# Pooled attention with routed experts on one core: k loaded once into 64 partitions, q in one load, and the first two heads' preparation spread over three engines

**Profile.** How to read it: one execution, slowest core, us unless ns; L and a number is a source line. 1 busy time by engine, 2 the same in 40 slices (tenths; PEclk the granted TensorE clock), 3 DMA queues, 4 the chain that set the end, 5 groups by cost and what they waited for, 6 DMA issues and landing times. The chain is left out here.

```text
span 863.3 us, 14404 instructions
## 1 busy us (share of the span) xinstructions
PE 835.5 (97%) x5390; PEld 535.7 (62%) x5391; DVE 468.2 (54%) x668; ACT 398.2 (46%) x570; POOL 336.1 (39%) x326
## 2 busy tenths in 40 slices
PE   5899999999999999999999998999999999999995
PEld 4687787887887878878788774543333333333331
DVE  4577577675676766867867554632232332422322
ACT  1566565665655655655656551233223223232230
POOL 6663573473374365366357401021122122221211
PEclk7899999999999999999999998999999999999999
DMA  9623524534433467344762105667615374001100
GB/s 216 169 62 98 145 62 104 139 72 115 118 104 97 108 70 153 97 104 103 195 160 97 36 9 185 243 223 247 232 40 171 111 264 164 24 32 31 36 24 18
DMA packets 55368, 100.93 MB, mean 117 GB/s; under 512 B 28629, under 2 KB 28629, under 8 KB 55320
## 3 DMA queue, kind: packets, MB, share of 16 engines
q1 hardware_dynamic: 51752, 90.03, 38.7%
q0 software_dynamic: 3568, 10.23, 3.7%
HBM read 90.78 MB, written 9.99 MB: 117 GB/s over the span
## 5 line engine op out<-in xcount | busy, mean ns | idle before, releaser
L840 DVE TENSOR_REDUCE negmax<-psum 128x1 f32<-128x1152 f32 x144 | 195.4, 1358 | 100.6 <-PE psum L518 79.1
L658 ACT ACTIVATE probs<-psum,negmax 128x1152 f32<-128x1152 f32 x128 | 156.7, 1224 | 71.8 <-DVE negmax L840 67.6
L518 PE MATMUL psum<-kstack,qstack 128*128 128x384 f32 x768 | 171.0, 359 | 9.2 <-DVE kstack L407 5.7
L543 PE MATMUL psum<-ident,probs 128*128 128x128 f32 x1152 | 160.2, 275 | 3.2 <-ACT probs L658 2.8
L543 PEld LDWEIGHTS psum<-ident,probs 128*128 128x128 f32 x1152 | 134.0, 142 | 15.6 <-issue 6.2
L518 PEld LDWEIGHTS psum<-kstack,qstack 128*128 128x128 f32 x768 | 132.2, 194 | 16.8 <-ACT probs L658 10.9
L1316 PE MATMUL psum<-wbuf,shared 128*64 x288 | 129.0, 601 | 3.8 <-DVE second L1508 3.8
L1318 PE MATMUL psum<-second,shared 128*64 128x512 f32 x288 | 129.0, 601 | 0.0
L1297 PE MATMUL psum<-wbuf,xgT 128*64 x288 | 127.4, 595 | 0.3 <-issue 0.3
L1299 PE MATMUL psum<-second,xgT 128*64 128x512 f32 x288 | 127.4, 595 | 0.0
L653 ACT ACTIVATE pT<-psum 128x512 f32<-128x512 f32 x160 | 95.3, 595 | 68.5 <-PE psum L543 66.8
(11 more groups left out here) (239 smaller groups left out, 980.3 us busy)
## 6 DMA issues: line engine op xcount, KB each, us to landing
wbuf<-in_w SPq DMA_DIRECT2D x64, 512.0 KB, 4.6
qraw<-in_q_t SPq DMA_DIRECT2D x64, 288.0 KB, 5.0
kraw<-in_k_t SPq DMA_DIRECT2D x64, 288.0 KB, 6.0
vraw<-in_v_t SPq DMA_DIRECT2D x16, 576.0 KB, 5.6
x_rows<-x_out SPq DMA_DIRECT2D x32, 128.0 KB
second<-in_w SPq DMA_DIRECT2D x8, 512.0 KB, 7.9
x_rows<-x_out SPq DMA_DIRECT2D x32, 16.0 KB
e_rows<-early_rows SPq DMA_DIRECT2D x4, 72.0 KB, 5.6
```

Source lines behind the costliest of these rows:

```text
L518: last = nc.tensor.matmul(dst[:, third, 0:THIRD], qstack[p % 2][:, part, tile_cols(side, i)], kstack[p % 2][:, side, third * THIRD:(third ...
L543: last = nc.tensor.transpose(dst[:, i * P:(i + 1) * P], probs[side][:, i, c * P:(c + 1) * P], ident[:])
L658: nc.scalar.activation(probs[side][:, i, :].rearrange("p (a b) -> p a b", a=3), slot(f, i)[:, :, 0:THIRD], ACT.Exp, bias=negmax[:, p % 2, ...
L840: nc.vector.tensor_reduce(negmax[:, p % 2, col:col + 1], slot(f, i)[:, :, 0:THIRD], AX.XY, ALU.max, negate=True).then_inc(max_ready, 1)
```

**Old kernel.**

| | us |
|---|---|
| median of 3 runs | 866.05 (865.8 to 866.7) |
| the profiled execution's own time | 865.11 |
| its span, first to last instruction | 863.3 |
| attention's last matmul ends | 526.9 |
| TensorE busy | 835.5 (97% of the span) |
| DVE / ACT / POOL busy | 468.2 / 398.2 / 336.1 |
| mean granted TensorE clock | 0.986 of full |

**Task.**

```python
# q, k, v: (4, 8, 1152, 64) float32; attention output x has 576 pooled queries
q_pool = q.reshape(B, H, S // 2, 2, D).mean(axis=3)
scores = scale * np.matmul(q_pool, k.transpose(0, 1, 3, 2))
scores = scores - np.max(scores, axis=-1, keepdims=True)
attn = np.exp(scores)
attn = attn / (np.sum(attn, axis=-1, keepdims=True) + 1e-09)
attn_out = np.matmul(attn, v)
# then, token by token, a gate picks one expert of 8 (it may keep the
# previous token's) and out = p[e] * (relu(x @ w1[e]) @ w2[e])
```

**Patch.**

- `kraw` has 64 partitions, and k comes in one DMA of 64 partitions instead of two. `round_k` writes partitions 0 to 63 of kstack, and `rest_k` reads partitions 0 to 63 of kraw and kstack and writes partitions 64 to 127.
- q is laid out twice in DRAM and comes in one DMA of 128 partitions instead of two of 64. The gates too.
- Pair 0 is prepared by three engines. DVE does the q split of side 0 and the remainder of its k. ACT rounds both k (an activation Copy, new, ahead of its main loop). POOL does the q split of side 1 and the remainder of its k, then the row numbers.
- The semaphores of side 0 and side 1 are separate; SP waits for them as before.
- `WARM_UP` is 34 instead of 24.

```diff
-WARM_UP = 24
+WARM_UP = 34
-    kraw = sb("kraw", [P, 2, SEQ])
+    kraw = sb("kraw", [DH, 2, SEQ])
...
         def load_q(p, side):
-            for half in range(2):
-                sp.dma_start(qraw[half * DH:(half + 1) * DH, side].rearrange("p f t -> p (f t)"),
-                             q_t[p, side]).then_inc(q_loaded[side], 16)
+            sp.dma_start(qraw[:, side].rearrange("p f t -> p (f t)"), q_t[p, side]).then_inc(q_loaded[side], 16)
         def load_k(p, side):
-            for half in range(2):
-                sp.dma_start(kraw[half * DH:(half + 1) * DH, side], k_t[p, side]).then_inc(k_loaded[side], 16)
+            sp.dma_start(kraw[:, side], k_t[p, side]).then_inc(k_loaded[side], 16)
...
-        for half in range(2):
-            sp.dma_start(gates_raw[half * DH:(half + 1) * DH], gates).then_inc(gates_loaded, 16)
+        sp.dma_start(gates_raw[:], gates).then_inc(gates_loaded, 16)
         load_v(0)
         for side in range(2):
-            sp.wait_ge(first_q, side + 1)
+            sp.wait_ge(first_q[side], 1)
             load_q(1, side)
-            sp.wait_ge(first_k, side + 1)
+            sp.wait_ge(first_k[side], 1)
             load_k(1, side)
...
     def round_k(unit, buf, side):
-        return unit.tensor_scalar(kstack[buf][:, side], kraw[:, side], 1.0, 1.0, ALU.mult, ALU.mult)
+        return unit.tensor_scalar(kstack[buf][0:DH, side], kraw[:, side], 1.0, 1.0, ALU.mult, ALU.mult)
     def rest_k(unit, buf, side):
-        return unit.tensor_tensor(kstack[buf][DH:P, side], kraw[DH:P, side], kstack[buf][DH:P, side].bitcast(F32), ALU.subtract)
+        return unit.tensor_tensor(kstack[buf][DH:P, side], kraw[:, side], kstack[buf][0:DH, side].bitcast(F32), ALU.subtract)
...
     # GpSimd
-        for side in range(2):
-            split_q(0, side).then_inc(first_q, 1)
+        split_q(0, 1).then_inc(first_q[1], 1)
+        pool.wait_ge(first_q[1], 1)
+        pool.wait_ge(first_k_round[1], 1)
+        rest_k(nc.gpsimd, 0, 1).then_inc(first_k[1], 1)
+        pool.wait_ge(first_k[1], 1)
...
     # ScalarE
+        for side in range(2):
+            act.wait_ge(k_loaded[side], 16)
+            nc.scalar.activation(kstack[0][0:DH, side], kraw[:, side], ACT.Copy).then_inc(first_k_round[side], 1)
...
     # VectorE
         projection_identity()
-        for side in range(2):
-            dve.wait_ge(k_loaded[side], 32)
-            round_k(nc.vector, 0, side).then_inc(first_k_step, 1)
-            dve.wait_ge(first_k_step, side + 1)
-            rest_k(nc.vector, 0, side).then_inc(first_k, 1)
+        dve.wait_ge(q_loaded[0], 16)
+        add_q(nc.vector, 0).then_inc(first_q_step, 1)
+        dve.wait_ge(first_q_step, 1)
+        scale_q(nc.vector, 0, 0).then_inc(first_q_step, 1)
+        dve.wait_ge(first_q_step, 2)
+        rest_q(nc.vector, 0, 0).then_inc(first_q[0], 1)
+        dve.wait_ge(first_k_round[0], 1)
+        rest_k(nc.vector, 0, 0).then_inc(first_k[0], 1)
...
-    return q_t, k_t, v_t, gates
+    return _np.concatenate([q_t, q_t], axis=2), k_t, v_t, _np.concatenate([gates, gates], axis=0)
```

More of the change, by code:

```diff
@@ L191, in attention @@
     q_step, k_step = sem("q_step"), sem("k_step")
-    first_q, first_k, first_k_step = sem("first_q"), sem("first_k"), sem("first_k_step")
+    first_q, first_k = [sem("first_q0"), sem("first_q1")], [sem("first_k0"), sem("first_k1")]
+    first_q_step, first_k_round = sem("first_q_step"), [sem("first_k_round0"), sem("first_k_round1")]
     q_split, k_split = sem("q_split"), sem("k_split")
@@ L392, in add_q @@
     def add_q(unit, side):
-        unit.tensor_tensor(qsum[:, side, 0], qraw[:, side, 0], qraw[:, side, 1], ALU.add).then_inc(q_step, 1)
+        return unit.tensor_tensor(qsum[:, side, 0], qraw[:, side, 0], qraw[:, side, 1], ALU.add)
     def scale_q(unit, buf, side):
         unit.tensor_scalar(qsum[:, side, 1], qsum[:, side, 0], SCORE_SCALE, 1.0, ALU.mult, ALU.mult)
-        unit.tensor_scalar(qstack[buf][:, 0, q_cols(side)], qsum[:, side, 0], SCORE_SCALE, 1.0, ALU.mult, ALU.mult).then_inc(q_step, 1)
+        return unit.tensor_scalar(qstack[buf][:, 0, q_cols(side)], qsum[:, side, 0], SCORE_SCALE, 1.0, ALU.mult, ALU.mult)
     def rest_q(unit, buf, side):
@@ L412, in split_q @@
         def split_q(p, side):
-            n = 2 * p + side
-            pool.wait_ge(q_loaded[side], 32 * (p + 1))
-            add_q(nc.gpsimd, side)
+            n = 2 * p + side - 1
+            pool.wait_ge(q_loaded[side], 16 * (p + 1))
+            add_q(nc.gpsimd, side).then_inc(q_step, 1)
             pool.wait_ge(q_step, 2 * n + 1)
-            scale_q(nc.gpsimd, p % 2, side)
+            scale_q(nc.gpsimd, p % 2, side).then_inc(q_step, 1)
             pool.wait_ge(q_step, 2 * n + 2)
@@ L451, in split @@
             split_q(p, side).then_inc(q_split, 1)
-            pool.wait_ge(k_loaded[side], 32 * (p + 1))
+            pool.wait_ge(k_loaded[side], 16 * (p + 1))
             round_k(nc.gpsimd, p % 2, side).then_inc(k_step, 1)
@@ L510, in score @@
                 if p == 0:
-                    pe.wait_ge(first_q, side + 1)
-                    pe.wait_ge(first_k, side + 1)
+                    pe.wait_ge(first_q[side], 1)
+                    pe.wait_ge(first_k[side], 1)
                 else:
@@ L753, in projection_gates @@
         def projection_gates():
-            dve.wait_ge(gates_loaded, 32)
+            dve.wait_ge(gates_loaded, 16)
             for half in range(2):
```

**Effect.** The edit saved 0.73% of the run time.

The changed kernel took 860.55 us in the median of 9 runs (855.77 to 861.83), the kernel before 866.13 beside it: a ratio of 0.9927, 95% interval 0.9908 to 0.9945. So it gains 0.7 to 0.9%, 5.6 and 8.8 us.

The account below looks back on a forecast made before the run. TensorE's own work bounds the long middle of attention, so the first 26 us decide: 3.25 + 2.2 + 0.66 + 1.1 = 7.2 us earlier, 866.05 - 7.2 = 858.9 us, range 857.0 to 862.3 (the forecast's own 858.0 to 859.9).

Parts of the forecast that it names:

- The loads: Pair 0's loads: q in 1.59 us instead of 2.58; landings at 5.1, 6.4, 8.0 and 9.3.
- The lock-out of DVE and POOL: Pair 0's split: DVE and POOL operations lock each other out; DVE's k remainder alone takes 1.2 us, until 8.85.
- The first score: Start of attention: TensorE's first score at 8.95 us instead of 12.20, 3.25 earlier.
- rival 2: First score late, by q no faster in one load or POOL's add in front: gain near 6.0, 860.0 us; chance 0.20.
- DVE's order, 2.2 us: Phase 0: without side 1's k split on DVE, tile 0's maximum follows its score, 2.2 us earlier still.
- ACT's second rounding: Pair 0, k of side 1: ACT rounds it from 9.3 to 10.5, before its first exponential is due.
- The clock, 0.66 + 1.1: Phase 0 at full clock: six score matmuls save 0.66 us, tile 2's score to phase 1's first transpose 1.1.
- The signs it named: Wrong if q lands at 6.1, DVE's L407 exceeds 1.3, first scores run at 0.50, or TensorE waits for POOL.
- Rival 5: Slower: rest_k crossing partition halves on POOL could set the pace, up to 910 us; chance 0.04.
- Rival 4: No change: side 1, now POOL's alone, takes the place of the wait, ready at 26.3 instead of 15.9; chance 0.04.
- rivals 1 and 2: Rival 1: clock stays at half in phase 0, gain 5.4, 860.6 us, chance 0.20; rival 2 has its own line.
- rival 3: Head of phase 1: the half-clock stretch after the first transposes falls away too, 1.7 us more, 857.2; chance 0.07.

Follow-up runs that it names:

- e2: The kernel before with the changed loads alone (q and gates in one load, k in one of 64 partitions, remainder across halves): 862.90 against 866.96 us, ratio 0.9954.
- e3: The changed kernel with 24 warm-up transposes instead of 34: 858.58 us against 866.96 for the kernel before, ratio 0.9909.
- g4: The changed kernel run again, unedited, on another occasion: 857.24 us against 866.06 for the kernel before, ratio 0.9909.
- h3: The kernel before with the changed loads alone, plus spare transposes in TensorE's gaps: 856.07 us against 858.44 for the kernel before with spare transposes.
- h4: The changed kernel plus spare transposes in TensorE's gaps: 853.26 us against 858.44 for the kernel before with spare transposes.
- e4: The changed kernel with k too laid out twice and loaded in one DMA of 128 partitions: 858.11 us against 866.96 for the kernel before, ratio 0.9896.
- g3: The kernel before with DVE taking the maxima of tiles 0 and 1 ahead of side 1's k split: 863.01 against 866.06 us, ratio 0.9962.
- g1: e4 plus spare transposes in TensorE's two gaps of phase 0: 856.66 us against 866.06 for the kernel before, ratio 0.9881.
- g2: g1 plus spare transposes between attention and experts and ahead of the last second-layer matmuls: 852.09 us, ratio 0.9841 to the kernel before.
- e1: The changed kernel with the old loads of q and k, so the three-engine split alone: 866.18 us against 866.96 for the kernel before, ratio 0.9986.
- h1: The kernel before with nothing changed but spare transposes in TensorE's gaps: 858.44 us, ratio 0.9902 to the kernel before.

**Why the prediction was right, point by point.**

- **What bounds it.** Right. TensorE waited 0.1 us between 40 and 500 us before and after; the gain arose ahead of 26 us, and the middle only passed it on, but for the stops near 320 us that single executions have.
- **The loads.** q of side 0 in 1.6 us and landing at 5.1: it landed at 4.2 to 4.7 in all profiles with the single load, 1.4 to 1.9 earlier than before where 1.0 was forecast. k at 6.4: 5.96 to 6.12 in four profiles of the single load (e2, e3, g4, h3), but 7.33 and 6.89 in the changed kernel's first and in h4. q of side 1 at 8.0 was wrong: 9.3 to 10.0. The sum priced each load by its own rate. This is the term that was mis-sized. Measured, a 128-partition load queued behind one of 64 partitions does not run at 372: k, q and k between q0's landing and k1's took 6.8 us in g4 (1.3 + 1.6 + 1.3 = 4.2 forecast), and 4.3 in e4, where every load has 128 partitions. For q the miss was covered by POOL's slack: side 1 was ready at 17.0 in g4 (15.9 forecast) and its score started at 19.11, 2.1 us of cover instead of 3.6. For k it was not, below.
- **The lock-out of DVE and POOL.** Right: DVE's remainder alone takes 1.35 (1.2 forecast, 1.69 to 2.43 in the earlier trace rows), in every profile of the three-engine split. In e4, where POOL's add starts during it, it is the add that takes 2.34 instead of 1.41.
- **The first score.** 8.95 forecast: 8.66 in g4, 10.03 in the first profile, by the 1.4 us by which k landed later there. That is rival 2's place, though neither of the mechanisms given for it. (With POOL's add in front the prediction's own figures add up to 10.35, not the 10.2 that it gives.)
- **DVE's order, 2.2 us.** Right, and shown alone by g3 (1.95).
- **ACT's second rounding "is over before its first exponential is due".** Wrong by the late landing of k of side 1 (10.9 instead of 9.3) in g4, where it cost 0.6 us.
- **The clock, 0.66 + 1.1.** Right in g4, wrong in the first profile: the clock fell at 10.50 with the engine 1.53 of 3.41 us busy up to then, where 2.25 had been forecast for the stretch from 5.85 to 9.27, the first score having come 1.1 us late. There the step from tile 2's score to the first transpose took 6.05 (5.6 forecast). The ten transposes more did not decide it (e3). The rule that transpose mode does not engage the full clock (the Trainium skill, TensorE: Matmul & The Clock Gate, Part 4: PE-mode transpose) does not hold here: in the earlier trace rows transposes alone brought the clock up, and with nothing but transposes in its gaps g1 kept it through phase 0.
- **How near g4 came.** Its first transpose is at 18.70 where 18.7 was forecast, in part by luck: 0.3 us more than forecast at the first score and 0.2 more behind tile 2's score (5.37 instead of 5.6) paid for the 0.6 lost at ACT.
- **The signs it named.** Two of its four signs of being wrong came: DVE's remainder took 1.35, over its 1.3, which cost 0.15 us, and in the first profile the first scores ran at 0.50 from 10.50 on. The other two did not: q landed at 4.26, and TensorE did not wait for POOL.
- **The end.** The forecast carried phase 0's gain unchanged to the end. It reaches the end of attention, 5.6 us in the first profile and 7.6 in g4, but the clock of the expert part and of the last layer falls differently in each execution, and the last layer's took 1.4 us of it in the first profile. The 1.3 us of SP's slow stores came on top.
- **Rivals.** Rival 5 is out: 2.641 us across halves, 2.644 inside. Rival 4 is out: TensorE never waited for side 1. The measured median lies with rivals 1 and 2 (860.6 and 860.0), the repeated one (857.24) at rival 3's number without its mechanism: the half-clock stretch behind the first transposes is still there in g4's profile (19.6 to 23.1). What put the two medians 3.3 us apart isn't known.

**What to carry to other kernels.**

Read what an engine's program has in front of the first consumer, not only the bottleneck's own waits: 2 us were lost on DVE without a wait of TensorE that named it. A transfer into 64 partitions can cost as much as one of twice the bytes into 128, and it holds up the ones queued behind it. Where one kernel's times spread by several us, hold the clock up with spare transposes in both kernels before comparing an edit of a few us; here that turned the gains of the split and the loads from 0.8 (not to be told from none) and 4.1 us into 3.7 and 2.4, and left in place it is itself worth as much as the change. See that the spare transposes end before the work behind them is due.

**What the runs showed of the hardware.**

- Ten to 24 transposes of the identity in each gap, where TensorE idled for 1.8 to 3.8 us without them, kept it at full clock in most executions (g2: a mean granted clock of 0.998 to 1.000 in five runs): 852.09 against 858.11 us for the same kernel without them (two occasions, ratios to the kernel before 0.9841 and 0.9896).
- Loads of 128 partitions ran at 412 GB/s, a mixture of 64 and 128 at 240 (e4 and g4, 4.50 to 9.00 us), and loads of 64 alone at 223 to 228. That agrees with the Trainium skill (SBUF — State Buffer, Door 1: The DMA port swizzle), by which 64 partitions reach half of the ports.
- The landing of the same first k load varied from 5.96 to 7.33 us between executions of the changed kernel. Why is open.
- In one execution of e1 TensorE stood still for 2.5 us from 323.8 us, and in five other profiles (g1, g2, g3, h1, h3) for 0.4 to 1.0 us between 317 and 328. Why is open.
- The 34 warm-up transposes took from 5.32 (g2) to 6.81 us (g1) in the seven profiles that have them: they speed up at another moment in each execution.
